# Expert stage of a fused attention and mixture kernel: weights stationary with 288 moving tokens in place of tokens stationary with 512 moving weight columns

### Which function is being tuned?

```
x = attention(q, k, v, w_phi)                    # (4, 576, 512)
u = x + (x^T U V)^T;  x = u + relu(u w_ch1) w_ch2
logits = x @ w_gate                              # 8 experts
for each batch b and token s, in order:
    fresh = argmax(logits[b, s])
    e = fresh if s == 0 or sigmoid(x[b, s] @ w_local) < 0.5 else the expert of token s - 1
    p = softmax(logits[b, s])
    h = relu(x[b, s] @ w1[e])                    # 512 -> 1024
    out[b, s] = p[e] * (h @ w2[e])               # 1024 -> 512
```

### What was edited?

The expert stage gets tiles of 288 tokens, gathered, turned and scattered as three groups of 96 rows. 128 columns of the weights are now the stationary operand and 288 tokens move: 96 matmuls for the first layer and 96 for the second. The first layer's result is already turned for the second, so the turn of the hidden rows is gone; the second layer's result comes out turned, is copied to SBUF by ACT, and is turned back on PE by 12 transposes. A tile's second layer follows its first in the same step. Split weights have one slot: the next expert's first-layer weights are split in the tile before, once its first layer is done, and its second-layer weights piece by piece within its first tile; unsplit weights have four buffers of their own. The routing tables, one-hots and early ids are made for groups of 96 rows.

```diff
     TOKENS = B * S
     JT = T * P
+    GR = 96
+    GPT = S // 2 // GR
+    ET = GR * GPT
     EARLY_T = 2
-    TILES = EARLY_T + (TOKENS - JT // E - E) // P + E
-    TP = TILES + TILES % 2
-    BIG_TILE = 2.0 ** 23 / P
-    FULL = TOKENS // P
+    EARLY_G = EARLY_T * GPT
+    TILES = EARLY_T + (TOKENS - JT // E - E) // ET + E
+    G = TILES * GPT
+    GP = G + G % 2
+    NCMP = TOKENS // ET + 1
+    WHOLE = 1.5 * 2.0 ** 23
+    FULL = TOKENS // ET
...
+        def x_bank(i, g):
+            if g == 0:
+                return 2 if isinstance(i, int) and i == 1 else 7
+            return HB[g - 1]
...
-        def turned_half(g, cols):
-            return bank[:, TURNED[g], cols].rearrange("p a (c n) -> p c a n", n=HALF)
+        def x_turn(i, g):
+            return bank[:, x_bank(i, g), 0:KC * GR].rearrange("p (c n) -> p c n", n=GR)
+
+        def x_part(xT, g):
+            return xT[:, :, GR * g:GR * g + GR]
...
+            sp.wait_ge(ch_used, NFC * NBLK)
+            for n in range(2 * EP):
+                load_piece(second, n, raw[:, n, :], raw_loaded[n])
             sp.wait_ge(tables_ready, 1)
-            with sp.Fori(EARLY_T + 1, TILES) as i:
-                with sp.If((table(sp, TODO, i, 7) & UP) != 0):
-                    split = table(sp, ORD, i, E - 1) * (2 * EP)
+            with sp.Fori(EARLY_T, TILES) as i:
+                with sp.If(table(sp, PREP, i, 1) != 0):
+                    before = table(sp, BEFORE, i, E - 2)
                     following = table(sp, NEXT, i, E - 1)
                     for n in range(2 * EP):
-                        sp.wait_ge(ew_lo, split + n + 1)
-                        if n == EP:
-                            sp.wait_ge(gathered, i * 16 + 32)
-                        load_piece(following, n, n)
-            sp.wait_ge(y_stored, load_last(sp) * 16 + 16)
+                        if n < EP:
+                            sp.wait_ge(up_lo, before * EP + n + 1)
+                        else:
+                            sp.wait_ge(down_lo, before * NEC + (n - EP + 1) * (NEC // EP))
+                        load_piece(following, n, raw[:, n, :], raw_loaded[n])
...
-            def step(i, par):
-                todo = table(act, TODO, i, 7)
-                with act.If((todo & (DOWN_LATER | DOWN_NOW)) != 0):
-                    prepare(i - 1, 1)
-                with act.If((todo & UP) != 0):
-                    prepare(i, 0)
-                h_relu(i, 0)
-                h_relu(i, 1)
-                hT_halves(i, 0)
-                hT_halves(i, 1)
-                x_hi_halves(i + 2, par)
+            def x_hi(i):
+                for g in range(GPT):
+                    act.wait_ge(x_turned, GPT * i + g + 1)
+                    act.activation(x_part(xT_hi, g), x_turn(i, g), ACT.Copy).then_inc(xT_hi_out, 1)
+
+            def h_hi(i, f):
+                act.wait_ge(a_done, NEC * i + f + 1)
+                act.activation(hT_hi[:, f], bank[:, HB[f % 2], 0:ET], ACT.Relu).then_inc(hT_hi_out, 1)
+
+            def y_copy(i, d):
+                act.wait_ge(b_done, KC * i + d + 1)
+                act.activation(yT[:, d], bank[:, CH[d % 2], 0:ET], ACT.Copy).then_inc(yT_out, 1)
+
+            def up_weights_hi(before):
+                for n in range(EP):
+                    act.wait_ge(raw_loaded[n], 16 * before + 16)
+                    act.activation(expert_piece(0, 0, n), raw[:, n, :].rearrange("p (c f) -> p c f", f=FE), ACT.Copy)\
+                       .then_inc(up_hi, 1)
+
+            def down_weights_hi(f, before):
+                per = NEC // EP
+                if f % per == 0:
+                    act.wait_ge(raw_loaded[EP + f // per], 16 * before + 16)
+                act.activation(down_chunk(0, f), raw[:, EP + f // per, f % per * DM:f % per * DM + DM], ACT.Copy)\
+                   .then_inc(down_hi, 1)
+
+            def next_up_weights(i):
+                with act.If(table(act, FIRST, i, 1) != 0):
+                    up_weights_hi(table(act, BEFORE, i, E - 2))
+
+            def step(i):
+                y_copy(i - 1, KC - 1)
+                first_ = table(act, FIRST, i, 1)
+                with act.If(first_ != 0):
+                    before = table(act, BEFORE, i, E - 2)
+                    for f in range(NEC):
+                        down_weights_hi(f, before)
+                        h_hi(i, f)
+                with act.If(first_ == 0):
+                    for f in range(NEC):
+                        h_hi(i, f)
+                x_hi(i + 1)
+                next_up_weights(i + 1)
+                for d in range(KC - 1):
+                    y_copy(i, d)
...
+            def h_lo(i, f):
+                dve.wait_ge(hT_hi_out, NEC * i + f + 1)
+                dve.scalar_tensor_tensor(out=hT_lo[:, f], in0=bank[:, HB[f % 2], 0:ET], scalar=0.0,
+                                         in1=hT_hi[:, f].bitcast(F32), op0=ALU.max, op1=ALU.subtract).then_inc(hT_out, 1)
+
+            def weigh(i):
                 if not (isinstance(i, int) and i == 0):
-                    dve.wait_ge(y_stored, 16 * i)
-                dve.tensor_tensor(y, bank[:, products, 0:DM], slot_p[:, ds(i, 1)].to_broadcast([P, DM]), ALU.mult)\
-                   .then_inc(y_out, 1)
+                    dve.wait_ge(y_stored, 16 * GPT * i)
+                for g in range(GPT):
+                    dve.wait_ge(y_turned, GPT * i + g + 1)
+                    dve.tensor_tensor(y[g], bank[0:GR, Y_TURNED[g], 0:DM],
+                                      slot_p[0:GR, ds(GPT * i + g, 1)].to_broadcast([GR, DM]), ALU.mult)\
+                       .then_inc(y_out, 1)
+
+            def up_weights_lo(before):
+                for n in range(EP):
+                    dve.wait_ge(up_hi, EP * before + n + 1)
+                    dve.tensor_tensor(expert_piece(0, 1, n), raw[:, n, :].rearrange("p (c f) -> p c f", f=FE),
+                                      expert_piece(0, 0, n).bitcast(F32), ALU.subtract).then_inc(up_lo, 1)
+
+            def down_weights_lo(f, before):
+                per = NEC // EP
+                dve.wait_ge(down_hi, NEC * before + f + 1)
+                dve.tensor_tensor(down_chunk(1, f), raw[:, EP + f // per, f % per * DM:f % per * DM + DM],
+                                  down_chunk(0, f).bitcast(F32), ALU.subtract).then_inc(down_lo, 1)
+
+            def next_up_weights(i):
+                with dve.If(table(dve, FIRST, i, 1) != 0):
+                    up_weights_lo(table(dve, BEFORE, i, E - 2))
+
+            def step(i):
+                first_ = table(dve, FIRST, i, 1)
+                with dve.If(first_ != 0):
+                    before = table(dve, BEFORE, i, E - 2)
+                    for f in range(NEC):
+                        down_weights_lo(f, before)
+                        h_lo(i, f)
+                with dve.If(first_ == 0):
+                    for f in range(NEC):
+                        h_lo(i, f)
+                x_lo(i + 1)
+                next_up_weights(i + 1)
+                weigh(i - 1)
...
+            def up_chunk(i, f):
+                if f == 0:
+                    pe.wait_ge(xT_out, GPT * i + GPT)
+                    if not (isinstance(i, int) and i < 2):
+                        pe.wait_ge(y_out, GPT * i - GPT)
+                elif f > 1:
+                    pe.wait_ge(hT_out, NEC * i + f - 1)
+                cols = slice(f * P, f * P + P)
+                w_hi, w_lo = expert_part(0), expert_part(1)
                 for c in range(KC):
-                    mm = pe.transpose(bank[:, 4, c * P:c * P + P], at[:, c * P:c * P + P], ident[:, :])
-                mm.then_inc(xg_used, 1)
-
-            def of_tile(i):
-                ord_ = table(pe, ORD, i, E - 1)
-                return ord_ & 1, ord_
-
-            def up_part(par, half, chunks, x_par=0):
-                w_hi, w_lo = expert_part(par, 0), expert_part(par, 1)
-                x_hi, x_lo = xT_hi_of[x_par], xT_lo_of[x_par]
-                cols = slice(half * 512, half * 512 + 512)
-                for c in chunks:
-                    mm = three(bank[:, half, :], x_hi[:, c], x_lo[:, c], w_hi[:, c, cols], w_lo[:, c, cols],
+                    mm = three(bank[:, HB[f % 2], 0:ET], w_hi[:, c, cols], w_lo[:, c, cols], xT_hi[:, c], xT_lo[:, c],
                                c == 0, c == KC - 1)
-                if c == KC - 1:
...
-            def down_part(i, par, chunks, products=5, waits=True):
-                w_hi, w_lo = expert_part(par, 0), expert_part(par, 1)
-                for c in chunks:
-                    if waits and c % 4 == 0:
-                        pe.wait_ge(hT_out, 2 * i + c // 4 + 1)
-                    mm = three(bank[:, products, 0:DM], hT_hi[:, c], hT_lo[:, c], down_chunk(w_hi, c),
-                               down_chunk(w_lo, c), c == 0, c == NEC - 1)
-                    if c == NEC // 2 - 1:
-                        mm.then_inc(b_half, 1)
-                if c == NEC - 1:
+                mm.then_inc(a_done, 1)
+
```

(195 more changed lines are left out.)

559 lines of the change are left out of this document (201 added, 358 removed).

### What does the profiler show before the change?

How to read it: one execution, slowest core, us unless ns; L and a number is a source line. 1 busy time by engine, 2 the same in 40 slices (tenths; PEclk the granted TensorE clock), 3 DMA queues, 4 the chain that set the end, 5 groups by cost and what they waited for, 6 DMA issues and landing times.

```text
span 852.8 us, 19745 instructions
## 1 busy us (share of the span) xinstructions
PE 835.5 (98%) x7380; PEld 723.5 (85%) x7381; DVE 401.6 (47%) x731; ACT 339.5 (40%) x752; POOL 244.9 (29%) x288
## 2 busy tenths in 40 slices
PE   8899999999999999999999999999999999999996
PEld 7898999799999899789989988988778888888885
DVE  4677777521255345326535763552774522612221
ACT  4677677411046226314613622551342523422221
POOL 4977887794000000000000000019252222112211
PEclk9999999999999999999999999999999999999999
DMA  6554343238322011102201210513522611311111
GB/s 159 141 139 126 108 121 92 65 124 26 3 86 63 25 50 62 38 1 75 63 13 50 63 36 38 198 50 115 182 94 105 241 49 44 122 49 49 44 34 49
DMA packets 36174, 68.03 MB, mean 80 GB/s; under 512 B 11352, under 2 KB 11480, under 8 KB 36120
## 3 DMA queue, kind: packets, MB, share of 16 engines
q1 hardware_dynamic: 26168, 44.90, 19.5%
q10 hardware_dynamic: 6512, 11.64, 4.6%
q0 software_dynamic: 3440, 10.75, 3.9%
HBM read 57.84 MB, written 9.98 MB: 80 GB/s over the span
## 4 chain that ended last, share of the span: by engine, by line
PE 92%; DVE 2%; POOL 2%; ACT 2%; issue 1%; ACTq 0%; POOLq 0%; DVEq 0%
PE bank L1749 24%; PE bank L1751 23%; PE bank L1750 23%; PE bank L1689 4%; PE bank L1634 4%; PE bank L1659 4%; PE bank L1644 1%; PE bank L1960 1%; PE bank L1796 1%; PE bank L1622 1%; PE bank L1825 1%; PE bank L1675 1%; DVE stage L1212 1%; ACT stage L1013 1%; PE bank L1952 1%
## 5 line engine op out<-in xcount | busy, mean ns | idle before, releaser
L1181 DVE SCALAR_TENSOR_TENSOR hid_lo<-bank,hid_hi 128x384 fp32r<-128x384 f32 x96 | 53.5, 557 | 210.2 <-ACT hid_hi L989 210.1
L1751 PE MATMUL bank<-uT_hi,W 128*128 128x384 f32 x384 | 129.6, 337 | 0.0
L1749 PE MATMUL bank<-uT_hi,W 128*128 128x384 f32 x384 | 129.4, 337 | 0.0
L1750 PE MATMUL bank<-uT_lo,W 128*128 128x384 f32 x384 | 128.9, 336 | 0.0
L989 ACT ACTIVATE hid_hi<-bank 128x384 fp32r<-128x384 f32 x96 | 46.9, 489 | 186.9 <-PE bank L1751 186.7
L1013 ACT ACTIVATE stage<-stage 128x512 f32<-128x512 f32 x135 | 84.6, 627 | 77.4 <-DVE stage L1212 70.9
L1749 PE MATMUL bank<-W,hid_hi 128*128 128x512 f32 x288 | 114.0, 396 | 0.3 <-DVE hid_lo L1181 0.3
L1751 PE MATMUL bank<-W,hid_lo 128*128 128x512 f32 x288 | 113.7, 395 | 0.0
L1750 PE MATMUL bank<-W,hid_hi 128*128 128x512 f32 x288 | 113.4, 394 | 0.0
L1212 DVE TENSOR_TENSOR stage<-rows,stage 128x512 f32<-128x512 f32 x135 | 88.9, 686 | 11.2 <-ACT stage L1013 8.5
L1450 DVE TENSOR_TENSOR hT_lo<-bank,hT_hi 128x512 fp32r<-128x512 f32 x34 | 23.3, 686 | 129.8 <-ACT hT_hi L1078 129.4
(11 more groups left out here) (305 smaller groups left out, 1533.2 us busy)
## 6 DMA issues: line engine op xcount, KB each, us to landing
rows<-in_moe_w SPq DMA_DIRECT2D x12, 1024.0 KB, 6.2
stage<-gate_rows ACTq DMA_DIRECT2D x38, 256.0 KB, 3.2
stage<-in_moe_w_ch SPq DMA_DIRECT2D x16, 512.0 KB, 4.2
qk_raw<-in_q SPq DMA_DIRECT2D x32, 144.0 KB, 3.7
vv<-in_v SPq DMA_DIRECT2D x32, 144.0 KB, 2.8
x_rows<-rows SPq DMA_DIRECT2D x6, 768.0 KB, 3.2
qk_raw<-in_k SPq DMA_DIRECT2D x30, 144.0 KB, 3.8
late_stage<-in_moe_w SPq DMA_DIRECT2D x4, 1024.0 KB, 6.8
```

The costliest lines, as they stand in the source:

```text
L1181: dve.scalar_tensor_tensor(out=hid_lo[:, n % 2], in0=bank[:, HB[n % 2], 0:TOK], scalar=0.0, in1=hid_hi[:, n % 2].bitcast(F32), op0=ALU.max ...
L1749: pe.matmul(dst, lhs_hi, rhs_hi, start=start, stop=False)
L1750: pe.matmul(dst, lhs_hi, rhs_lo, start=False, stop=False)
L1751: return pe.matmul(dst, lhs_lo, rhs_hi, start=False, stop=stop)
```

### How fast was the old version?

| | |
|---|---|
| median of 3 runs | 852.67 us (852.57 to 853.88) |
| profiled execution, span | 852.8 us |
| PE busy | 835.5 us (98%) |
| weight loads on PE busy | 723.5 us (85%) |
| DVE / ACT / POOL busy | 401.6 / 339.5 / 244.9 us |
| PE share of the chain that ended last | 92% |
| granted clock of PE | 1.00 in every stretch up to 840 us |
| last weighing by DVE begins | 846.40 us |

### What was expected?

TensorE was taken to bound the expert stage. From 852.7 us, 19 us were gained and 10 us added (end 3, routing stalls 3, expert changes 3, early one-hots and ids 1), giving 844 us, range 836 to 864.

### What happened to the run time?

New time over old: 0.9967, so close to no change.

The changed kernel takes 850.74 us (848.45 to 852.70, 8 runs) against 853.62 us of the kernel before (852.53 to 858.88, 8 runs): a ratio of 0.9967, 95% interval 0.9954 to 0.998. Its profiled execution took 850.65 us with a span of 848.7 us.

A forecast was written before the change was run, and what follows sets the result against it.

The forecast's parts named there:

- the price of the end: Behind the last product: copying, turning back, weighing in three parts and scattering the last result three times costs 3 us more.
- Where the gain comes from: Expert stage: eight unpadded 288-token tiles at 27.9 us, 223 us, replace 20 at 12.08 us, 242 us: 19 us gained.
- 6 us of stalls: Expert stage: 3 us while the first two tiles run beside routing one-hots, 3 us for weight splits at expert changes.
- Routing beside the first two tiles: Start of expert stage: the first two tiles run beside the larger routing one-hots, costing 3 us of stalls.
- What runs beside the dense layer: Beside the dense layer: more early one-hots and ids cost 1 us.
- The other side, weight loads as the floor: Expert stage: loads hold matmul starts 0.155 us apart, not 0.136; 1536 matmuls cost 29 us more, 873 us; slower: chance 0.24.

### Why was the prediction wrong?

The direction was right and the mechanism in the stage too; the kernel came out 2.9 us faster and not 8.7 us, because the price of the end was wrong: behind the last product the kernel grew by 10.7 us and not by 3 us, and about half of that was nine empty passes of a loop.

**Where the gain comes from: right.** The forecast read four experts of about 576 tokens from the distance of two weight splits, so eight tiles of 288 without padding in place of 20 of 128. It priced a product at 0.136 us and a tile at 27.9 us. Measured: 0.133 us, and 27.92 us within an expert. That the tile came out to 0.02 us is luck in part: its 192 products took 25.6 us and not 26.1 us, and its 24 turns 2.3 us and not 1.8 us. A row costs 27.92/288 = 96.9 ns where it cost 12.03/128 = 94.0 ns (the old tile's period was 12.03 us), so the new form of the products is 3% dearer per row, and the gain comes from 2304 rows in place of 2560. The stretch from the first to the last product of the expert stage fell from 249.6 to 232.3 us, 17.3 us; the forecast had 13 us for it, 19 us less 6 us of stalls. The stalls were fewer: PE stood idle for 3.5 us in this stretch against 0.8 us before, 2.7 us more and not 6. It waited 2.0 us at the first change of expert, since ACT held a copy of results back behind the wait for the routing tables (with the copy first, the kernel took 848.8 us in place of 850.8 us). At the later changes, 1.1 us came from the order of the splits: with the first hidden chunk split ahead of the weights, their periods fell from 28.90 and 28.30 us to 28.17 and 27.91 us. Routing beside the first two tiles, for which the forecast had 3 of the 6 us, cost hardly any idle time (two waits, 0.6 us).

**The end: the step that failed.** The forecast put the copy, the turning back, the three weighings and the three scatters of the last result at 3 us more than before. From the end of the last product to the end of the span it took 6.6 us before and 17.3 us after, 10.7 us more. This is the main reason why so little was gained. About half of it is no work at all. The loop over possible further tiles runs from 8 to 16, and with these inputs none of the nine is used. Each engine still steps through nine empty passes ahead of the last copy and the last turns, and PE stood still for 5.1 us. The granted clock was then 0.50, and the 12 last turns took 2.8 us. With these passes under one condition the idle time was 0.6 us, the turns took 1.7 us at a granted clock of 1.00, and the kernel took 845.5 us in place of 850.8 us. Nine further empty passes added 3.0 us. The kernel before has three empty passes and 0.4 us of idle time; with nine more put into it, it stood still 3.5 us and took 859.7 us in place of 853.9 us. The forecast took the number of tiles from the distance of the splits and never counted the passes that do nothing. The other half is the work that the forecast had named and priced too low. With the passes skipped, 11.7 us still lie between the last product and the end, 5.1 us more than before and not 3 us: 1.8 us more up to the first weighing, for the copy and the turns, and 3.3 us more behind it, for three weighings and scatters in a row.

**What runs beside the dense layer: too low.** The forecast had 1 us for more one-hots and ids of the first tiles. From the same landmark in the dense layer (its last product with `z_hi`) to the first turn of tokens it was 3.2 us more in the profiled execution, 90.0 us against 86.8 us. In executions with a full clock it was 1.2 to 1.9 us more. Most of that fits the 54 products of five columns that find the ids: they start over 2.4 us, the 18 of before over 0.45 us. In the profiled execution of the changed kernel, as in some others, the granted clock behind them was 0.50 for about 3 us, which cost about another 1.5 us. With the ids found in three places the clock stayed at 1.00 there, yet the median was 851.7 us. In its profiled execution the clock fell at 655 us instead, beside the wait for the copy; what held the median up in the others stays open.

**The other side, weight loads as the floor: not what happened.** The prediction feared that the loads would hold a product at 0.155 us, which gave 873 us, a time outside its own range. With the middle one of three products cut to 96 columns, three products took 0.373 us and the thin one 0.107 us. So a product with its load does have a floor, and it lies at 0.107 us, under the 0.133 us of 288 columns. The 188 ns that a load shows is no distance of starts.

**What beats both.** With the passes skipped, the copy and the hidden chunk put first, and the ids in three places, the 288-token kernel takes 841.5 us, 0.984 of the kernel before: 2.5 us under what was forecast for the change as it stood.

### What carries over to other kernels?

When a kernel goes to larger tiles, count the passes of every loop that is sized for the worst case, not only those that do work: behind the last product nothing hid them here, and one condition around the loop gave back 5.3 us. Price the end by itself, from the end of the last product to the end of the kernel, with each copy, turn and scatter in the row. For the cost of a small product take the distance of starts, and test the floor by cutting the moving columns of one product of a group.

### What did the runs show of the hardware?

- Idle time of PE was paid for twice. With nine more empty passes in the kernel before, PE stood idle 3.1 us longer and the kernel took 2.7 us more on top: behind the 3.5 us of idle time the granted clock was 0.50 from 835 to 841 us, and a 512-column product started every 0.43 us in place of 0.23 us. In the changed kernel the clock was 0.50 behind 5.1 us of idle time, and the last 12 turns took 2.77 us; behind 0.56 us of idle time (passes skipped) they took 1.67 us.
- Rows of thin products went with a fall of the clock without idle time: behind 54 products of five columns in 2.6 us the granted clock was 0.50 to 0.59 between 518 and 521 us in five executions and 1.00 in three. What decides between them was not found.
- An empty pass of a loop with a condition in it held PE back by 0.34 to 0.36 us with a short body (nine more in either kernel) and 0.5 us with the body of a tile's step (nine skipped).
- A weight load of 128 columns for a split product is recorded with 188 ns at full clock, whether products start every 0.133 or 0.227 us, and followed the one before it by as little as 0.11 us. The loads for turns of tokens, 128 columns of 96 rows, are recorded with 140 ns and stand 0.083 us apart.
